# One level of Strassen's algorithm in the first product of the ELU layer of a three-part kernel, over two blocks of 384 tokens

### What does this kernel compute?

```python
# attn_out of attention: x is (1536, 512) after the heads are joined
h = np.maximum(np.maximum(x @ w1, x @ w2), x @ w3)     # w1, w2, w3 (512, 768)
x = h @ w_out                                          # w_out (768, 512)

def _moe2_ref(x, w_in, w_out):                         # w_in (512, 2048), w_out (2048, 512)
    h = x @ w_in
    g = np.where(h > 0.0, h, 1.0 * (np.exp(np.minimum(h, 0.0)) - 1.0))
    return (g @ w_out).astype(np.float32)
```

### What was edited?

The first product of the ELU layer is done by one level of Strassen's algorithm (the form with seven products and shared sums). The four blocks of `w_in` are two halves of the 512 inputs by two tiles of hidden units; the other operand has two halves of the inputs by two blocks of 384 tokens. So a step is one of 8 groups of two hidden tiles for the 768 tokens of one of 2 batches: 7 products of 6 matmuls of 128x384. Sums of weight blocks are made by DVE at each step (`in_sums`), sums of token blocks once for each batch (`mix`). Products are added up in PSUM where they can be, and by DVE otherwise (`five`, `six`, `c22`, `c12`, `c21`); then each of a step's four tiles of 128x384 goes through ELU, which is now two passes on ACT and one on DVE, and through the split. Within the loop over groups, PE multiplies only the first block's tiles into the result (18 matmuls of 128x512 in a group); the second block's tiles are kept and multiplied behind the loop, and `w_out` tiles are loaded and split a second time for that. Cut to its core (`place` puts a buffer at a given address; loads, buffers and semaphores are left out):

```diff
-STEPS_2 = CHUNKS * M2
-TILES_C = CHUNK // P
+BLOCK = HALF
+TILES_B = BLOCK // P
+GROUPS = M2 // 2
+TILES_W = 3
...
+def result_steps():
+    early = [(n, (0,)) for n in range(M2 - 2)]
+    return early + [(0, (1,)), (1, (1,)), (M2 - 2, (0, 1)), (M2 - 1, (0, 1))] + [(n, (1,)) for n in range(2, M2 - 2)]
+RESULT = result_steps()
+STEPS_R = len(RESULT)
+FIRST_B = M2 - 2
+TILES_G = 4
...
+        y = place("y", [P, KD, B * S], at_x)
+        mix_hi = place("mix_hi", [P, 7, 2, BLOCK], at_xl, FP32R)
+        mix_lo = sb("mix_lo", [P, 7, 2, BLOCK], FP32R)
+        g_sb = place("g_sb", [P, 2, BLOCK], at_xl + word * 14 * BLOCK)
...
+        ring = [(3, 4, 5, 6, 7), (0, 1, 2, 5, 6)]
+        acc_at = [[(0, 1, 2), (3, 7, 4)], [(3, 7, 4), (0, 6, 1)]]
+        def xzy(q, i):
+            return banks[:, ring[q // GROUPS][(3 * (q % GROUPS) + i) % 5], 0:BLOCK]
...
+            def mix_high(p, k0, k1, before, i, j, copies):
+                act.wait_ge(y_done, copies)
+                src = [block(p, 0, 0, k0, k1), block(p, 0, 1, k0, k1), block(p, 1, 1, k0, k1), block(p, 1, 1, k0, k1),
+                       block(p, 1, 0, k0, k1), block(p, 1, 0, k0, k1), block(p, 0, 1, k0, k1)]
+                idx = (0, 4, 2, 5, 1, 3, 6)
+                need = (0, 1, 0, 2, 0, 3, 4)
+                for n in range(i, j):
+                    if need[n]:
+                        act.wait_ge(mix_sum, before // MIXES * 4 + need[n])
+                    act.activation(mix_hi[:, idx[n], k0:k1, :], src[n], ACT.Copy).then_inc(mix_hi_done, 1)
+            def in_high(q):
+                act.wait_ge(in_loaded[q % 2], 32 * (q // 2 + 1))
+                if q >= 2:
+                    act.wait_ge(p4_ready, q - 1)
+                act.activation(in_h[q % 2][0][:], in_raw[q % 2][:, 1:4, :], ACT.Copy).then_inc(in_hi, 1)
+                act.wait_ge(in_sum, 4 * (q + 1))
+                act.activation(in_h[q % 2][1][:], in_raw[q % 2][:, 4:8, :], ACT.Copy).then_inc(in_hi, 1)
+            def out_high(r):
+                act.wait_ge(out_loaded[r % TILES_W], 16 * (r // TILES_W + 1))
+                steps_done(act, r - TILES_W)
+                act.activation(out_h[r % TILES_W][:], out_raw[r % TILES_W][:], ACT.Copy).then_inc(out_hi, 1)
+            def below(tile, h):
+                wait(act, g_done, tile - 1)
+                act.activation(neg[:, tile % 2, :], h, ACT.Relu, scale=-1.0).then_inc(relu_done, 1)
+            def exponent(tile):
+                act.wait_ge(relu_done, tile + 1)
+                act.activation(neg[:, tile % 2, :], neg[:, tile % 2, :], ACT.Exp, scale=-1.0).then_inc(elu_exp, 1)
+            def g_high(tile, dst):
+                act.wait_ge(g_done, tile + 1)
+                act.activation(dst, g_sb[:, tile % 2, :], ACT.Copy).then_inc(gh_done, 1)
+            def last_tile(q):
+                act.wait_ge(c21_done, q + 1)
+                below(4 * q + 3, c21)
+                exponent(4 * q + 3)
+            def last_high(q):
+                p, g = q // GROUPS, q % GROUPS
+                steps_done(act, p * STEPS_R + 2 * g - 1)
+                g_high(4 * q + 3, g1h[:, 1, :])
+            def copy_out(k):
+                acc = acc_at[k // 2][k % 2]
+                for t in range(0, TILES_B, 2):
+                    act.wait_ge(out_ready, k * TILES_B + t + 1)
+                    wait(act, stored, k * TILES_B * 16)
+                    act.activation(o_sb[:, t, :], banks[:, acc[t], :], ACT.Copy).then_inc(out_copied[0], 1)
...
+            for p in range(B):
+                for g in range(GROUPS):
+                    q = p * GROUPS + g
+                    if g:
+                        last_tile(q - 1)
+                    act.wait_ge(p1_ready, q + 1)
+                    wait(act, c21_done, q)
+                    act.activation(first, xzy(q, 0), ACT.Copy).then_inc(p1_done, 1)
+                    if g:
+                        last_high(q - 1)
+                        if q + 1 < B * GROUPS:
+                            in_high(q + 1)
+                    out_high(p * STEPS_R + 2 * g)
+                    out_high(p * STEPS_R + 2 * g + 1)
+                    act.wait_ge(x_ready, q + 1)
+                    below(4 * q, xzy(q, 0))
+                    exponent(4 * q)
+                    act.wait_ge(c22_done, q + 1)
+                    below(4 * q + 1, c22)
+                    steps_done(act, p * STEPS_R + (2 * g - 2 if g else -1))
+                    g_high(4 * q, g1h[:, 0, :])
+                    exponent(4 * q + 1)
+                    act.wait_ge(c12_done, q + 1)
+                    below(4 * q + 2, c12)
+                    g_high(4 * q + 1, g2h[:, 2 * g + 1, :])
+                    exponent(4 * q + 2)
+                    g_high(4 * q + 2, g2h[:, 2 * g, :])
+                last_tile(q)
+                out_high(p * STEPS_R + 2 * GROUPS)
+                last_high(q)
+                if p == 0:
+                    act.wait_ge(p4_ready, GROUPS)
+                for r in range(2 * GROUPS + 1, STEPS_R):
+                    out_high(p * STEPS_R + r)
+                    if r == FIRST_B + 6:
+                        copy_out(2 * p)
+                    if p == 0:
+                        at = r - 2 * GROUPS - 1
+                        if at < MIXES:
+                            mix_high(1, 0, 2, 2 * MIXES, at, at + 1, KD * CHUNKS)
+                        if at == MIXES:
+                            in_high(GROUPS + 1)
+                copy_out(2 * p + 1)
...
+            def mix(p, k0, k1, before, i, j):
+                b11, b12 = block(p, 0, 0, k0, k1), block(p, 0, 1, k0, k1)
+                b21, b22 = block(p, 1, 0, k0, k1), block(p, 1, 1, k0, k1)
+                for n in range(i, j):
+                    if n == 0:
+                        dve.tensor_tensor(b12, b12, b11, ALU.subtract).then_inc(mix_sum, 1)
+                        mix_low(b11, 0, k0, k1, before + 1)
+                        mix_low(b12, 4, k0, k1, before + 2)
+                    if n == 1:
+                        mix_low(b22, 2, k0, k1, before + 3)
+                        dve.tensor_tensor(b22, b22, b12, ALU.subtract).then_inc(mix_sum, 1)
+                        mix_low(b22, 5, k0, k1, before + 4)
+                    if n == 2:
+                        mix_low(b21, 1, k0, k1, before + 5)
+                        dve.tensor_tensor(b21, b21, b22, ALU.subtract).then_inc(mix_sum, 1)
+                        dve.tensor_tensor(b12, b22, b11, ALU.subtract).then_inc(mix_sum, 1)
+                        mix_low(b21, 3, k0, k1, before + 6)
+                        mix_low(b12, 6, k0, k1, before + 7)
+            def mix_low(src, idx, k0, k1, count):
+                dve.wait_ge(mix_hi_done, count)
+                dve.tensor_tensor(mix_lo[:, idx, k0:k1, :], src, mix_hi[:, idx, k0:k1, :].bitcast(FP32),
+                                  ALU.subtract).then_inc(mix_lo_done, 1)
+            def in_sums(q):
+                dve.wait_ge(in_loaded[q % 2], 32 * (q // 2 + 1))
+                a = [in_raw[q % 2][:, i, :] for i in range(8)]
+                a21, a22, a11, a12, s4, s1, s2, s3 = a
+                dve.tensor_tensor(s1, a21, a22, ALU.add).then_inc(in_sum, 1)
+                dve.tensor_tensor(s3, a11, a21, ALU.subtract).then_inc(in_sum, 1)
+                dve.wait_ge(in_sum, 4 * q + 1)
+                dve.tensor_tensor(s2, s1, a11, ALU.subtract).then_inc(in_sum, 1)
+                dve.wait_ge(in_sum, 4 * q + 3)
+                dve.tensor_tensor(s4, a12, s2, ALU.subtract).then_inc(in_sum, 1)
+            def out_low(r):
+                dve.wait_ge(out_hi, r + 1)
+                dve.tensor_tensor(out_l[r % TILES_W][:], out_raw[r % TILES_W][:],
+                                  out_h[r % TILES_W][:].bitcast(FP32), ALU.subtract).then_inc(out_lo[1], 1)
+            def elu(tile, h):
+                dve.wait_ge(elu_exp, tile + 1)
+                wait(dve, gh_done, tile - 1)
+                dve.scalar_tensor_tensor(out=g_sb[:, tile % 2, :], in0=neg[:, tile % 2, :], scalar=-1.0, in1=h,
+                                         op0=ALU.add, op1=ALU.max).then_inc(g_done, 1)
+            def g_low(tile, hi, lo):
+                dve.wait_ge(gh_done, tile + 1)
+                dve.tensor_tensor(lo, g_sb[:, tile % 2, :], hi.bitcast(FP32), ALU.subtract).then_inc(gl_done, 1)
+            def last_sum(q):
+                dve.wait_ge(p4_ready, q + 1)
+                dve.tensor_tensor(c21, xzy(q, 2), first, ALU.add).then_inc(c21_done, 1)
+            def copy_out(k):
+                acc = acc_at[k // 2][k % 2]
+                dve.wait_ge(out_ready, k * TILES_B + 2)
+                wait(dve, stored, k * TILES_B * 16)
+                dve.tensor_copy(o_sb[:, 1, :], banks[:, acc[1], :]).then_inc(out_copied[1], 1)
...
+            in_sums(0)
+            in_sums(1)
+            dve.wait_ge(y_done, 2 * CHUNKS + 2)
+            mix(0, 0, 1, 0, 0, 3)
+            mix(0, 1, 2, MIXES, 0, 1)
+            dve.wait_ge(y_done, 3 * CHUNKS + 2)
```

(174 more changed lines are left out.)

277 lines of the change are left out of this document (147 added, 130 removed).

### What does the profiler show before the change?

One profiled execution on the slowest core, in us unless ns is written; L12 is line 12 of the kernel. 1 busy time (PEld: TensorE's weight loads), 2 busy tenths in 40 slices (PEclk: granted clock), 3 DMA queues, 4 the chain that ended last, 5 costly groups with the idle time before them and its releaser, 6 DMA issues.

```text
span 740.4 us, 9821 instructions
## 1 busy us (share of the span) xinstructions
PE 719.4 (97%) x3469; PEld 617.2 (83%) x3469; DVE 383.3 (52%) x616; ACT 423.6 (57%) x820; POOL 369.1 (50%) x333
## 2 busy tenths in 40 slices
PE   7789999999999999999999999999999999999998
PEld 6689998999998878888888888788888888888886
DVE  6858888988888864222222221243344433344333
ACT  4588989989899883221221121355555555555553
POOL 6467888888898882030110010254445444454442
PEclk8999999999999999999999999999999999999999
DMA  7746456463673020011000010133334333343331
GB/s 149 159 110 135 90 135 140 103 134 83 135 182 69 1 86 0 1 44 42 22 21 10 14 35 29 58 110 89 100 100 143 113 86 100 101 142 113 87 100 58
DMA packets 79321, 63.50 MB, mean 86 GB/s; under 512 B 29080, under 2 KB 68712, under 8 KB 79272
## 3 DMA queue, kind: packets, MB, share of 16 engines
q1 hardware_dynamic: 77416, 62.47, 33.1%
q10 hardware_dynamic: 1856, 0.40, 0.3%
HBM read 40.91 MB, written 3.15 MB: 59 GB/s over the span
## 4 chain that ended last, share of the span: by engine, by line
PE 77%; ACT 12%; issue 3%; POOL 3%; DVE 2%; SPq 1%; DMA 1%; ACTq 0%; POOLq 0%; DVEq 0%
PE banks L781 15%; PE banks L783 15%; PE banks L782 15%; PE banks L1131 6%; PE banks L1135 6%; PE banks L1132 6%; ACT probs L398 5%; ACT p_hi L399 4%; PE banks L692 3%; PE banks L694 2%; PE banks L693 2%; PE banks L663 2%; PE banks L677 2%; POOL p_lo L332 2%; PE banks L678 2%
## 5 line engine op out<-in xcount | busy, mean ns | idle before, releaser
L940 POOL TENSOR_TENSOR wl<-raw,wh 128x512 fp32r<-128x512 f32 (+2 forms) x104 | 143.5, 1399 | 293.9 <-ACT wh L955 293.9
L332 POOL TENSOR_TENSOR p_lo<-probs,p_hi 128x384 fp32r<-128x384 f32 x192 | 198.4, 1051 | 54.0 <-ACT p_hi L399 53.3
L781 PE MATMUL banks<-xh,wh 128*128 128x512 f32 x408 | 159.0, 390 | 0.2 <-DVE total L605 0.2
L783 PE MATMUL banks<-xh,wl 128*128 128x512 f32 x408 | 158.8, 389 | 0.0
L782 PE MATMUL banks<-xl,wh 128*128 128x512 f32 x408 | 158.8, 389 | 0.0
L534 DVE TENSOR_REDUCE half_max<-banks 128x1 f32<-128x384 f32 x192 | 99.3, 546 | 28.7 <-PE banks L663 27.9
L398 ACT ACTIVATE probs<-banks 128x384 f32<-128x384 f32 x192 | 95.0, 495 | 28.4 <-PE banks L678 21.8
L1067 DVE TENSOR_SCALAR g_sb<-banks 128x512 f32<-128x512 f32 x48 | 33.2, 691 | 120.2 <-ACT neg L1022 120.2
L399 ACT ACTIVATE p_hi<-banks 128x384 fp32r<-128x384 f32 x192 | 95.0, 495 | 0.0
L781 PEld LDWEIGHTS banks<-xh,wh 128*128 128x128 f32 x408 | 76.5, 188 | 16.3 <-DVE total L605 0.5
L783 PEld LDWEIGHTS banks<-xh,wl 128*128 128x128 f32 x408 | 76.6, 188 | 15.9
(11 more groups left out here) (121 smaller groups left out, 1187.4 us busy)
## 6 DMA issues: line engine op xcount, KB each, us to landing
operands<-wh SPq DMA_DIRECT2D x36, 384.0 KB, 6.9
raw<-in_moe_w_in SPq DMA_DIRECT2D x48, 256.0 KB, 2.7
raw<-in_moe_w_out SPq DMA_DIRECT2D x48, 256.0 KB, 2.8
raw<-in_moe_w SPq DMA_DIRECT2D x18, 256.0 KB, 3.6
wl<-wh SPq DMA_DIRECT2D x9, 384.0 KB, 6.3
v_raw<-in_v SPq DMA_DIRECT2D x16, 192.0 KB, 2.5
out_dram<-out_sb SPq DMA_DIRECT2D x12, 256.0 KB, 2.1
q_raw<-in_q SPq DMA_DIRECT2D x15, 192.0 KB, 3.6
```

What stands on the lines that cost most here:

```text
L332: pool.tensor_tensor(p_lo[:, at, :], probs[:, step % RING, :], p_hi[:, at, :].bitcast(FP32), ALU.subtract).then_inc(pl_done, 1)
L781: pe.matmul(out, sh, mh, start=first, stop=False)
L783: last = pe.matmul(out, sl, mh, start=False, stop=final)
L940: pool.tensor_tensor(wl[:, j, at:at + cols], raw[:, j, at:at + cols], wh[:, j, at:at + cols].bitcast(FP32), ALU.subtract).then_inc(w_ready, 1)
```

### What were the times without the change?

| | before |
|---|---|
| measured, median of 3 runs | 741.75 us (741.73 to 742.94) |
| the profiled execution: its span | 740.4 us |
| PE busy | 719.4 us (97%), 3469 matmuls |
| PEld (weight loads, beside PE) busy | 617.2 us (83%) |
| DVE busy | 383.3 us (52%) |
| ACT busy | 423.6 us (57%) |
| POOL busy | 369.1 us (50%) |
| chain that ended last, by engine | PE 77%, ACT 12%, issue 3%, POOL 3%, DVE 2% |

### What happened to the run time?

Slower: a run takes 9.6% more time than it did.

| | before | after |
|---|---|---|
| measured, median | 741.88 us | 813.04 us (812.59 to 814.38) |
| ratio of the times, 95% interval | | 1.0959 (1.0942 to 1.0975) |
| the profiled execution: its span | 740.4 us | 810.9 us |
| PE busy, matmuls | 719.4 us, 3469 | 733.6 us, 3565 |
| DVE busy | 383.3 us | 513.0 us |

What follows compares the result with a forecast made beforehand. PE was taken to bound the ELU layer before, with a long ACT-DVE chain added by the change. Terms -11 + 34 + 8 gave about +31 us, taken as +24 us for possible overlap: 766 us, range 748 to 778 us.

Steps and rivals of the forecast that it cites:

- the round: ELU layer's inner loop: ACT and DVE pass tiles back and forth, 13.9 us a group against PE's 11.5 us; 34 us idle.
- the hand-overs: Between ACT's and DVE's passes in a group: some 21 of 0.04 us, taking the chain from 13.0 to 13.9 us.
- the prediction's own sum: Whole kernel: -11 us of PE work, +34 us idle in groups, +8 us at batch ends, about +31 us.
- the point: Whole kernel: forecast time of 766 us, with +24 us taken instead of +31 us as chain steps may overlap better.
- PE's own saving: First product of the ELU layer: 672 shorter matmuls take 118.9 us instead of 129.8 us, 11 us less for PE.
- The ends of the loops: End of each batch's loop: PE idles about 4 us more, waiting for last tiles and the next weight tile; 8 us in the sum.

### Why the time rose by 71 us, and what the prediction of 766 us missed

**The main cause: DVE's passes from SBUF wait until POOL's running pass is over.** In the changed kernel DVE adds up blocks of `in_raw` (four 128x256 passes) just when POOL takes the low parts of the next weights from the same memory. The passes took 1.96, 2.62, 1.48 and 0.43 us, 6.5 us together in one group and 5.8 us in the mean of all, where 0.42 us each is their own length. ACT has ended the exponential of the group's first tile at 563.33 us, and DVE starts the ELU pass that it feeds at 567.54 us, 4.2 us later. With POOL's passes in the loops cut to a few columns, and no other edit, the time fell from 813.0 to 757.5 us, and a group of the loop (two hidden tiles for 768 tokens) from 16.93 to 12.77 us; that ELU pass then starts 0.03 us behind the exponential. So 55.6 of the 71 us go with POOL's passes. They are collisions and not waits for POOL's results: 51 of them lie between the first and the last group of the two loops, and there the changed kernel's profile shows no wait of PE for POOL; at the ends of the loops such waits are 3.0 us, and 1.6 us with the passes cut.

The page "SBUF — State Buffer" of the Trainium skill states in its section "SBUF: two separate sides" that DVE and GpSimd share a pair of ports by an exclusive lock, which the one that starts first holds for the whole instruction, and that a DVE pass takes part with two SBUF inputs (against a GpSimd pass that reads SBUF) or in a two-port mode. The traces agree as far as they go: the sums, with both operands in SBUF, ended some 0.29 us behind POOL's passes; passes with one operand in PSUM took their usual 0.55 us beside POOL's 1024 columns; and one-operand SBUF passes, which took 0.29 us when free, were held too (807.7 us with them in place of the sums). That these run in a two-port mode, no trace shows.

The trace of the kernel before had the sign, in its attention part: the same pass of DVE from SBUF took 0.54 us at one place and 1.33 us at another, beside POOL, and a POOL pass that started 0.01 us behind the short one took 1.39 us, where 1.00 to 1.02 us is usual.

```profile
73.84 1.33 DVE L584 TENSOR_TENSOR x<-x,inv 128x384 f32<-128x384 f32 x1
...
89.79 0.54 DVE L584 TENSOR_TENSOR x<-x,inv 128x384 f32<-128x384 f32 x1
...
89.80 1.39 POOL L332 TENSOR_TENSOR p_lo<-probs,p_hi 128x384 fp32r<-128x384 f32 x1
```

**The direction and the mechanism of the round were right.** The prediction said that ACT and DVE, each in program order, pass the tiles back and forth for longer than PE works on a group. With POOL's passes cut a group takes 12.77 us, against 11.4 us of matmuls on PE. With some passes of ACT and DVE moved into waits as well, a group takes 11.57 us, PE shows no wait in the loops, and the time is 738.4 us: the moves were worth 19.0 us, 16.8 of them in 14 groups.

**Its size was off.** It was reckoned at 13.9 us a group, 34 us in all: ten passes of ACT and nine of DVE over 384 columns, four weight passes of ACT and the hand-overs, all in a row. In the kernel with POOL's passes cut, ACT's timeline from the first exponential of a group (559.03 us) to that of the next (571.80 us) has five waits for DVE, in brackets:

```profile
560.65 0.53 ACT L1112 ACTIVATE sums<-sums 128x384 f32<-128x384 f32 x1 [1.09 <-DVE sums L1331]
561.08 0.51 ACT L1122 ACTIVATE g1h<-g_sb 128x384 fp32r<-128x384 f32 x1
...
562.68 0.53 ACT L1112 ACTIVATE sums<-sums 128x384 f32<-128x384 f32 x1 [0.68 <-DVE sums L1335]
...
564.76 0.53 ACT L1122 ACTIVATE g2h<-g_sb 128x384 fp32r<-128x384 f32 x1 [0.68 <-DVE g_sb L1269]
...
566.38 0.52 ACT L1112 ACTIVATE sums<-sums 128x384 f32<-128x384 f32 x1 [1.09 <-DVE sums L1280]
...
568.15 0.52 ACT L1122 ACTIVATE g1h<-g_sb 128x384 fp32r<-128x384 f32 x1 [0.31 <-DVE g_sb L1269]
```

The waits are 3.85 us together, where the prediction put 5.8 us for DVE's passes and the hand-overs: some of DVE's passes run beside ACT. ACT's own passes are 8.9 us, where it put 8.1: there are thirteen over 384 columns and not ten, but in a train each costs less than it is shown (0.51 to 0.53 us long, starts 0.43 us apart). Together that is 1.1 us less in each group than reckoned. With 12.77 us for 13.9, the prediction's own sum gives about 757 us, which is the time without collisions. That the point stood at 766 us, nearer to the measured 813, is luck: the round was taken too long, and that did not stand for the collisions.

**PE's own saving was right.** At the full clock, 672 matmuls at 0.1745 us are 117.3 us, against 129.8 us: 12.5 us less, where 11 were said.

**The step that failed is a missing term.** The prediction priced each DVE pass by the length of a pass of its size, and did not put POOL's passes beside them in time, so it had nothing for collisions; they measured 55.6 us. The four sums were not in the round at all: at their own length they fit beside ACT's weight passes, and the kernel with POOL's passes cut bears that out. Held to some 6 us they ran on for 4.2 us (16.93 against 12.77 us a group) behind ACT and became the longest step of the round. The whole sum, from the medians: 741.9 - 12.5 (PE) + 55.6 (collisions) + 19.0 (the round) leaves 9.0 us of the 813.0. For these the profile of the kernel of 738.4 us shows 7.4 us of PE's waits outside the middle of the loops, 3.6 of them for result weights, and its 14 groups of 11.57 against 11.4 us are 2.4 us, for which it shows no wait. The ends of the loops were reckoned at 8 us; in the changed kernel PE waits 5.5 us for result weights there.

**The lower clock of PE is an effect here.** Soon after a wait of 3.3 us the matmuls of 384 columns start 0.32 us apart, ten or so of them, and then 0.175 us apart. The granted clock is 0.50 from 569.2 to 572.4 us, the 1.2 GHz level, and 1.00 from 572.7 us on, the 2.4 GHz level. The slow ones take some 1.8 us more in a group, but nothing waits for them. One group earlier, where the same happens, the product that DVE adds up next is done at 553.6 us, and DVE comes to it at 556.8 us; and PE still waits 3.3 us for DVE later in each group. With POOL's input weight passes cut the time fell without an edit on PE.

**What order alone gives back.** With the sums behind the ELU of the second and third tile, DVE's own pass over the result weights (`out_low`) between POOL's two passes over the input weights, and two of ACT's weight passes in its waits, the whole work took 745.8 us, 1.005 times the kernel before (1.003 to 1.008). The eighth of the first product that is saved is worth 12.5 us on PE. In this version the groups (11.90 us against 11.4 us of matmuls, 7 us in 14 groups) and the ends of the loops give all of it back.

### What carries over to other kernels?

When a change puts passes of DVE from SBUF beside passes of POOL, lay both timelines side by side: a pass of DVE can cost as much as POOL's whole running pass (2.62 us for 0.42 here), and the profile shows the wait as a long pass, not as idle time, so look for groups of one form with several lengths. Give DVE one operand in PSUM, or issue its SBUF passes where POOL is idle, and read the order again after each move, since the collision goes to the next pass. Reckon a chain by the distance between starts and by the waits that are left in it, not by all its passes in a row, and do not expect a saving of an eighth of the matmuls to survive a round between two engines that is as long as PE's work.

### What did the runs show of the hardware that was not expected?

- A one-operand fp32 pass of 128x256 from SBUF to SBUF takes 0.29 us on DVE against 0.42 us for a two-operand one, and is held by POOL as well (1.83, 2.50 and 1.36 us).
- A held DVE pass ends behind POOL's pass by less than its own length, in every size seen by some 0.13 us: 0.15 us for 0.29 (128x256, one operand), 0.28 to 0.29 for 0.42 (128x256, two operands), 0.42 to 0.43 for 0.55 (128x384), 0.55 for 0.68 (128x512). So part of it runs before or beside the wait; which part, no run shows.
- POOL's passes get longer too. 1024 columns took 2.59 us beside the train of sums, and 2.39 to 2.41 us where the sums had been moved away. 512 columns took 1.29 us in a place with no sum of DVE beside them, and 1.44 to 1.72 us beside the sums.
